# Block products for both token halves of the second layer, with adding transfers to the output

## The diff under test

All units of the second layer from `f = 1` on, in both halves, get the seven block products in the down-projection; `f = 0` has plain products in both halves (`light`). Both halves share the tiles of one hidden operand set (with a second buffer `h5` for S1 and S4 of half 1), and the sums are no longer kept in SBUF: ScalarE copies the first eight tiles of a unit from PSUM into `x_all[j]`, VectorE adds the last six, and the whole 1.5 MB of `x_all[j]` goes to the output in DRAM, stored by SyncE for `f = 0` and for later `f` by an adding DMA that GpSimd issues. Where before the bank was scaled by the probability, half 1 now multiplies the hidden values by broadcast rows `p_row[j]`, as half 0 did. ScalarE makes the high parts of the up weights of block `f + 1` in the units of half 1 (`split_w_hi`), where GpSimd made them. The output has one tensor, transposed for both halves. The diff is cut to its core.

```diff
-CHANGE = ((0, 0, 0, 2, 2, 2, 2), (0, 0, 0, 2, 2, 2, 2), (2, 2, 2, 2, 1, 1, 2), (0, 0, 1, 1, 1, 1, 1))
-
-PLAIN, HEAVY = (1, 2, 2, 2, 2, 2, 0), (2, 2, 0, 1, 2, 0, 2)
-
-TILES2 = [3, 4, 5, 0, 1, 2]
+CHANGE = ((0, 0, 0, 2, 2, 2, 2), (0, 0, 0, 2, 2, 2, 2), (2, 2, 2, 2, 2, 2, 2), (0, 0, 2, 2, 2, 2, 2))
+
+STEADY = (2, 2, 2, 2, 2, 2, 2)
...
-    return UNITS2[q - Q1][1] == 0 and q != Q1
+    return UNITS2[q - Q1][0] > 0
 
 
 def down_tiles(q):
 
-    return T1N if q == Q1 else PARTS if heavy(q) else T2N
+    return PARTS if heavy(q) else T1N
...
+            def store(q):
+                j = UNITS2[q - Q1][1]
+                sp.wait_ge(posted, down_first(q + 1))
+                sp.dma_start(out_t[j], x_all[j][:, :, :, :]).then_inc(stored[j], 16)
...
-            load_p(0)
+            load_p(0, 0)
+            load_p(0, 1)
             load_wd(D1 + 1)
-            for f in range(2, F2):
-                load_w(F1 + f)
+            load_w(F1 + 2)
+            store(Q1)
+            load_w(F1 + 3)
+            load_wd(D1 + 2)
+            for f in range(3, F2):
+                if f < F2 - 1:
+                    load_w(F1 + f + 1)
                 load_wd(D1 + f)
+                if f == 3:
+                    store(Q1 + 3)
                 if f % NE == 0:
-                    load_p(f // NE)
-            for parts, half, a in ((8, 0, 1), (10, 0, 0), (12, 1, 1), (14, 1, 0)):
-                sp.wait_ge(posted, down_first(NQ - 2) + parts)
-                c = slice(2 * half, 2 * half + 2)
-                sp.dma_start(out_t[:, c, a, :], x_all[0][:, c, a, :]).then_inc(stored, 16)
-            for i in range(T2N):
-                t = TILES2[i]
-
-                halves = 2 if i == T2N - 1 else 1
-                for half in range(halves):
-                    o = slice(DM // halves * half, DM // halves * (half + 1))
-                    sp.wait_ge(posted, down_first(NQ - 1) + i + half + 1)
-                    sp.dma_start(out[t][:, o], out_acc[:, t, o]).then_inc(stored, 16)
-            sp.wait_ge(stored, 16 * (4 + T2N + 1))
+                    load_p(f // NE, 0)
+                    load_p(f // NE, 1)
+            for j in range(J):
+                sp.wait_ge(stored[j], 16)
+                sp.wait_ge(added[j], 16 * (F2 - 2 - j + len(QUADRANTS)))
...
+            def add_parts(q):
+
+                f, j = UNITS2[q - Q1]
+                if f == 1 + j:
+                    pool.wait_ge(stored[j], 16)
+                else:
+                    pool.wait_ge(added[j], 16 * (f - 1 - j))
+                if f < F2 - 1:
+                    pool.wait_ge(posted, down_first(q + 1))
+                    nc.gpsimd.dma_start(out_t[j], x_all[j][:, :, :, :], accum_op=ALU.add,
+                                        max_dma_last_dim=6 * KB).then_inc(added[j], 16)
+                    return
+                for parts, half, a in QUADRANTS:
+                    pool.wait_ge(posted, down_first(q) + parts)
+                    c = slice(2 * half, 2 * half + 2)
+                    nc.gpsimd.dma_start(out_t[j][:, c, a, :], x_all[j][:, c, a, :], accum_op=ALU.add).then_inc(added[j], 16)
...
             split_wd_lo(D1 + 1)
-            for f in range(2, F2):
-                split_w(F1 + f)
-                split_wd(D1 + f)
+            split_w(F1 + 2)
+            sum_w(F1 + 3)
+            add_parts(Q1 + 1)
+            split_wd(D1 + 2)
+            split_w_lo(F1 + 3)
+            for f in range(3, F2):
+                split_wd_hi(D1 + f)
+                if f < F2 - 1:
+                    sum_w(F1 + f + 1)
+                add_parts(Q_OF[(F1 + f - 1, 0)])
+                split_wd_lo(D1 + f)
+                add_parts(Q_OF[(F1 + f - 1, 1)])
+                if f < F2 - 1:
+                    split_w_lo(F1 + f + 1)
+            for q in range(NQ - 2, NQ):
+                add_parts(q)
...
             def part2(q, i, n):
 
-                f, s = UNITS2[q - Q1][0], i % 2
+                (f, j), s = UNITS2[q - Q1], i % 2
                 d = D1 + f
                 _, xs, ws, first, _ = DOWNS[i // 2]
+                g = GROUP_OF[xs]
                 pe.wait_ge(wd_ready, wd_count(d, i // 2))
-                pe.wait_ge(hid_split[GROUP_OF[xs]], part_round(f) + 1)
+                if xs == "A22":
+                    pe.wait_ge(a22_split, part_round(q) - RP + 1)
+                else:
+                    pe.wait_ge(hid_split[g], part_round(q) + 1)
                 pe.wait_ge(posted, n - 1)
                 c = slice(P * s, P * s + P)
+                hi, lo, b = (h5_hi, h5_lo, HS[xs] - 5) if j and g == 3 else (h4_hi, h4_lo, HS[xs])
                 mm = three(bank[6 + s][:, 0:TB], wd4_hi[d % 2][:, WS2[ws], c], wd4_lo[d % 2][:, WS2[ws], c],
-                           h4_hi[:, HS[xs], :], h4_lo[:, HS[xs], :], first, True)
-                mm.then_inc(down_done, 1)
-
-            def tile2(q, i, n, half=0, halves=1):
-
-                d = D1 + UNITS2[q - Q1][0]
-                t = TILES2[i]
-                pe.wait_ge(wd_ready, wd_count(d, NP))
-                pe.wait_ge(h_ready, h_count(q) + (3 if t >= SPB else 4))
-                pe.wait_ge(posted, n - 1 + half)
-                o = slice(DM // halves * half, DM // halves * (half + 1))
-                for v in range(2):
-                    c = slice(CH * (t % SPB), CH * (t % SPB) + CH)
-                    mm = three(bank[6 + (n + half) % 2][:, o], h2_hi[:, v, t // SPB, c],
-                               h2_lo[v][t // SPB][:, c], wd2_hi[d % 2][:, v, o], wd2_lo[d % 2][:, v, o], v == 0, v == 1)
+                           hi[:, b, :], lo[:, b, :], first, True)
...
-                tiles = HEAVY if heavy(q) else PLAIN
-                unit(q, n=n, tiles=tiles)
-                n += sum(tiles)
-            last = DOWN1 + len(JOBS2) - 1
-            for m in range(n, last):
+                unit(q, n=n, tiles=STEADY)
+                n += sum(STEADY)
+            for m in range(n, DOWN1 + len(JOBS2)):
                 down2(m)
-            for half in range(2):
-                tile2(NQ - 1, T2N - 1, last, half, 2)
...
+            def a22_hi(q):
+                act.wait_ge(hid2_ready, inner_count(q) + 2)
+                if heavy(q - 1):
+                    act.wait_ge(down_done, down_first(q - 1) + 8)
+                elif q == Q1 + 3:
+                    act.wait_ge(down_done, down_first(q - 2) + 8)
+                nc.scalar.activation(h4_hi[:, HS["A22"], :], c22[:, 0, :], ACT.Copy).then_inc(a22_hi_ready, 1)
...
+            def post_part(q, first, last):
+                f, j = UNITS2[q - Q1]
+                for i in range(first, last):
+                    n, s = down_first(q) + i, i % 2
+                    _, _, _, _, (half, a) = DOWNS[i // 2]
+                    act.wait_ge(down_done, n + 1)
+                    if i == 0:
+                        act.wait_ge(posted, n)
+                        if f == 1 + j:
+                            act.wait_ge(stored[j], 16)
+                        else:
+                            act.wait_ge(added[j], 16 * (f - 1 - j))
+                    nc.scalar.activation(x_all[j][:, 2 * half + s, a, :], bank[6 + s][:, 0:TB], ACT.Copy).then_inc(posted, 1)
...
-            def unit_plain(q):
-                f, s = UNITS2[q - Q1][0], q % 2
+            def unit_heavy(q):
                 copy_up(q, "M1", m1)
-                hidden_hi4(f, 3)
+                hidden_hi4(q - 1, 2)
+                hidden_hi4(q - 1, 3)
+                f, j = UNITS2[q - Q1]
+                if j and f < F2 - 1:
+                    split_w_hi(F1 + f + 1)
                 copy_up(q, "M6", u2)
-                act.wait_ge(c11_ready, q + 1)
-                act.wait_ge(down_done, tiles_before(D1 + f - 1))
-                relu_hi(q, 0, 0, bank[3 * s + 2][:, 0:TB])
+                if q > Q1 + 4:
+                    post_part(q - 1, 0, 4)
                 copy_up(q, "M7", u3)
-                act.wait_ge(c22_ready, q + 1)
-                relu_hi(q, 1, 1, c22[:, 0, :])
-                act.wait_ge(up_done, up_count(q, "M4"))
-                relu_hi(q, 0, 1, bank[3 * s][:, 0:TB])
-                act.wait_ge(c12_ready, q + 1)
-                relu_hi(q, 1, 0, bank[3 * s + 1][:, 0:TB])
-
-            def unit_heavy(q):
-                f = UNITS2[q - Q1][0]
+                hidden_hi4(q, 0)
                 if q > Q1 + 4:
-                    copy_up(q, "M1", m1)
-                copy_up(q, "M6", u2)
-                hidden_hi4(f, 0)
-                copy_up(q, "M7", u3)
-                hidden_hi4(f, 2)
-                hidden_hi4(f, 1)
+                    post_part(q - 1, 4, 8)
+                a22_hi(q)
+                hidden_hi4(q, 1)
...
+            def post2(q, first, last):
+
+                j = UNITS2[q - Q1][1]
+                for i in range(first, last):
+                    n, s = down_first(q) + i, i % 2
+                    _, _, _, _, (half, a) = DOWNS[i // 2]
+                    dve.wait_ge(down_done, n + 1)
```

(173 more changed lines are left out.)

269 lines of the change are left out of this document (103 added, 166 removed).

## The computation

```python
def _moe_ref(x, w_gate, w_val, w_out, rms_g):
    rms = np.sqrt(np.mean(x * x, axis=-1, keepdims=True) + 1e-06)
    xn = x / rms * rms_g
    g = xn @ w_gate
    silu = g * (1.0 / (1.0 + np.exp(-g)))
    return silu * (xn @ w_val) @ w_out            # d_ff 1536

def _moe2_ref(x, domain_probs, w1, w2):           # x 1536x512, w1 4x512x1024, w2 4x1024x512
    p = domain_probs / (domain_probs.sum(-1, keepdims=True) + 1e-09)
    out = np.zeros((N, D), dtype=np.float32)
    for e in range(E):
        h = np.maximum(x @ w1[e], 0.0)
        out += p[:, e:e + 1] * (h @ w2[e])
    return out
```

## Where the time went without the edit

| | value |
|---|---|
| time, median of 3 | 821.48 us |
| profiled execution | 820.89 us, span 819.1 us |
| TensorE matmul busy | 807.5 us (99%), 4888 matmuls |
| VectorE busy | 662.9 us (81%) |
| ScalarE busy | 277.7 us (34%) |
| GpSimd busy | 579.7 us (71%) |
| 440 to 800 us (second layer): TensorE | 40.00 busy in each 40 us |
| 440 to 800 us: VectorE, ScalarE, GpSimd | 288 us (80%), 93 us (26%), 231 us (64%) |
| DMA, mean over the span | 55 GB/s |
| granted TensorE clock | full in every stretch |

### Profiler output for the unedited kernel

One profiled execution on the slowest core, in us unless ns is written; L12 is line 12 of the kernel. 1 busy time (PEld: TensorE's weight loads), 2 busy tenths in 40 slices (PEclk: granted clock), 3 DMA queues, 4 the chain that ended last, 5 costly groups with the idle time before them and its releaser, 6 DMA issues.

```text
span 819.1 us, 14051 instructions
## 1 busy us (share of the span) xinstructions
PE 807.5 (99%) x4888; PEld 769.1 (94%) x4888; DVE 662.9 (81%) x1104; ACT 277.7 (34%) x509; POOL 579.7 (71%) x646
## 2 busy tenths in 40 slices
PE   8999999999999999999999999999999999999998
PEld 8889999999999998998899999999999999999997
DVE  4799968888888869985877877977977887887876
ACT  3586643333333334641222222222222322322321
POOL 3899996959687848982998568568559559559500
PEclk9999999999999999999999999999999999999999
DMA  9812002100010101101002101101100111110004
GB/s 349 326 41 78 27 26 27 53 26 27 26 52 26 50 29 46 52 2 52 26 27 70 52 1 52 52 6 67 52 15 38 52 33 39 52 50 4 27 1 154
DMA packets 17347, 44.81 MB, mean 55 GB/s; under 512 B 4608, under 2 KB 7040, under 8 KB 17280
## 3 DMA queue, kind: packets, MB, share of 16 engines
q1 hardware_dynamic: 16992, 43.27, 15.1%
q10 hardware_dynamic: 288, 0.65, 0.2%
HBM read 40.76 MB, written 3.16 MB: 54 GB/s over the span
## 4 chain that ended last, share of the span: by engine, by line
PE 90%; DVE 5%; issue 2%; DMA 2%; SPq 1%; ACT 0%; DVEq 0%
PE bank L720 30%; PE bank L722 29%; PE bank L721 29%; DMA ring<-qkv 2%; DVE probs L1280 1%; PE bank L699 1%; DVE out_acc L1506 0%; DVE h_raw L1474 0%; DVE x_all L1300 0%; PE bank L649 0%; PE bank L669 0%; DVE wd_raw L1384 0%; DVE x_lo L352 0%; DVE x_sum L348 0%; DVE h_raw L1372 0%
## 5 line engine op out<-in xcount | busy, mean ns | idle before, releaser
L720 PE MATMUL bank<-x_hi,w_hi 128*128 128x384 f32 x784 | 263.5, 336 | 1.4 <-issue 0.7
L722 PE MATMUL bank<-x_lo,w_hi 128*128 128x384 f32 x784 | 262.5, 335 | 0.0
L721 PE MATMUL bank<-x_hi,w_lo 128*128 128x384 f32 x784 | 262.4, 335 | 0.0
L504 POOL TENSOR_TENSOR w_lo<-w_raw,w_hi 128x256 fp32r<-128x256 f32 x196 | 159.2, 848 | 4.7 <-ACT w_hi L914 2.6
L720 PEld LDWEIGHTS bank<-x_hi,w_hi 128*128 128x128 f32 x784 | 147.2, 188 | 6.4 <-issue 3.6
L721 PEld LDWEIGHTS bank<-x_hi,w_lo 128*128 128x128 f32 x784 | 147.2, 188 | 2.9
L722 PEld LDWEIGHTS bank<-x_lo,w_hi 128*128 128x128 f32 x784 | 147.2, 188 | 0.0
L515 POOL TENSOR_TENSOR wd_raw<-wd_raw 128x256 f32<-128x256 f32 x76 | 60.5, 817 | 119.7 <-DMA wd_raw<-wd 118.2
L720 PE MATMUL bank<-h_hi,wd_hi 128*128 128x384 f32 x398 | 134.3, 337 | 4.1 <-issue 1.7
L722 PE MATMUL bank<-h_lo,wd_hi 128*128 128x384 f32 x398 | 133.3, 335 | 0.0
L721 PE MATMUL bank<-h_hi,wd_lo 128*128 128x384 f32 x398 | 133.2, 335 | 0.0
(11 more groups left out here) (105 smaller groups left out, 1180.9 us busy)
## 6 DMA issues: line engine op xcount, KB each, us to landing
w_raw<-wu SPq DMA_DIRECT2D x28, 512.0 KB, 4.3
ring<-qkv SPq DMA_DIRECT2D x23, 512.0 KB, 9.2
wd_raw<-wd SPq DMA_DIRECT2D x22, 512.0 KB, 3.5
p_row<-p_rows SPq DMA_DIRECT2D x8, 192.0 KB, 4.8
out_t<-x_all SPq DMA_DIRECT2D x4, 384.0 KB, 2.4
out<-out_acc SPq DMA_DIRECT2D x5, 256.0 KB, 2.0
ring<-qkv ACTq DMA_DIRECT2D x1, 512.0 KB, 7.5
y_first<-t_y_decay SPq DMA_DIRECT2D x1, 256.0 KB, 8.2
```

The costliest lines, as they stand in the source:

```text
L504: nc.gpsimd.tensor_tensor(w_lo[c % 2][:, WS[ws], :, :], w_block(c, ws), w_hi[c % 2][:, WS[ws], :, :].bitcast(F32), ALU.subtract).then_inc( ...
L720: pe.matmul(dst, s_hi, m_hi, start=first, stop=False, skip_group_check=True)
L721: pe.matmul(dst, s_lo, m_hi, start=False, stop=False, skip_group_check=True)
L722: return pe.matmul(dst, s_hi, m_lo, start=False, stop=last, skip_group_check=True)
```

## A guess before measuring

TensorE was taken as the second layer's limit: 821.5 us, less 15 for cheaper matmuls, plus 3 for stalls and 3.5 at the end, gives 813; with the stall term possibly zero, 811 was likeliest, range 804 to 826.

## On the chip

New time over old: 1.1138, so slower.

The changed kernel took 914.5 us (median of 4, 913.16 to 916.61) against 821.3 us for the kernel before on the same chip: ratio 1.1138, 95% interval 1.1113 to 1.1163. It is 93 us slower. The profiled execution has a span of 913.6 us.

The account below looks back on a forecast made before the run.

Parts of the forecast that it names:

- TensorE's gain: Second layer's inner blocks: 168 short matmuls replace 126 short and 36 long, 30.15 to 29.16 us, about 15 us less over 15 blocks.
- VectorE's list: Second layer, each unit: VectorE's operations total 13.6 us, 93% of TensorE's 14.6 us, where it had 80%.
- stalls of TensorE: Waits for VectorE's postings in many second-layer units, some tenths of a us each, 3 us in all, possibly zero.
- The adding transfers: Output transfers of 1.5 MB a unit, estimated at 7 to 12 us, nearly or just fitting before their tile is reused.
- the 11 us of room: Time from GpSimd's issue of an adding transfer to the first posting that reuses its tile, about 11 us.
- the way that the prediction named as the strongest to the other side: Adding transfer 3 us beyond its window, or delaying GpSimd's weight splits: 2 us a block, 827 us; slower by over 0.2%: 0.15.
- The end: After the last half's products: about 2 us more idle time and a last adding store from GpSimd, 3.5 us together.

## Review

### Why the prediction was wrong

Forecast was 811 us, faster, in a range of 804 to 826; measured were 914.5 us. The main cause of the 93 us is that GpSimd, behind an adding transfer to the output, shut VectorE out of SBUF for whole runs of its weight subtractions, so that single VectorE operations with both inputs in SBUF took 3 to 7 us instead of 0.55 or 0.95 us, and TensorE stood still for up to 5.2 us and then ran for 5 us at half clock. One extra wait in each of these runs, with all other work kept, took the time from 914.5 to 874.4 us; moving the runs in time took it to 848.0 us with the same transfers.

**TensorE's gain.** The prediction took 0.99 us a block, 15 us in all, from replacing 36 long matmuls (512 columns) by 42 short ones (384). The cost of a short matmul at full clock was right: 0.174 us between starts after the change too. So was the price of a block before: ten blocks took 30.2 us each in the mean, by the distance of the same GpSimd operation, where 30.15 were reckoned. The remark that neither matmul's cost is proportional to its columns was wrong, 0.1736 us for 384 and 0.230 us for 512 being 0.452 and 0.449 ns a column; the sum does not use it. The gain never showed in a time. With GpSimd's runs moved in time TensorE did 215 to 224 matmuls in all but one stretch of 40 us, where the kernel before did 211 to 220, but a block of that moved kernel still took 30.66 us (from 601.07 to 631.73 us) and not 29.16: once a block, in 11 waits of up to 1.2 us from 440 to 816 us, TensorE waited for a posting.

**VectorE's list.** This is the step that failed. The prediction priced VectorE's work at 13.6 us a unit from mean durations before, with three operations at 0.79 us and two at 0.95 us, and foresaw stalls of TensorE of 3 us in all. Those means were taken where the kernel before had placed its operations with two SBUF operands: all but those that read the tile c22 fell into the 9 us or so in which GpSimd waited for weights. One block of the kernel before, GpSimd and then VectorE:

```profile
600.95 5.25 POOL L504 TENSOR_TENSOR w_lo<-w_raw,w_hi 128x256 fp32r<-128x256 f32 x7
615.56 2.95 POOL L515 TENSOR_TENSOR wd_raw<-wd_raw 128x256 f32<-128x256 f32 x4 [9.36 <-DMA wd_raw<-wd]
```

```profile
608.95 0.55 DVE L1474 TENSOR_TENSOR h_raw<-h_raw 128x384 f32<-128x384 f32 x1
...
614.49 0.95 DVE L1480 TENSOR_TENSOR h_lo<-h_raw,h_hi 128x768 fp32r<-128x768 f32 x1
```

After the change the list stretches over the whole unit and GpSimd's runs stand across it. The hidden sum S2, a subtraction of 384 columns with both inputs in SBUF, took 2.08 us in the mean and 6.09 us at most, the 768-element low parts 1.35 us instead of 0.95. VectorE was busy 36 of 40 us, and much of that was waiting, since the record of a held operation holds its wait too. The Trainium skill, SBUF — State Buffer, sections "SBUF: two separate sides" and "Who interferes with whom", states that a VectorE instruction with two SBUF inputs contends with a GpSimd instruction that reads SBUF, and that the one that comes second is blocked until the first has finished. The trace agrees on which operations are hit (postings, which read one input from PSUM, stayed at 554 ns) and, behind plain transfers, mostly on the amount (0.98 us instead of 0.55, though 2.84 us at most). Behind an adding transfer the blockade lasted to the end of a run of seven or eight instructions, 6.09 us, and there the measurement decides.

**Why it spread to TensorE.** The pause is a chain: S2 late, then the postings behind it in VectorE's order, then the matmul that needs their bank. From the end of the up product M3 to the posting that TensorE needs, the prediction counted 4.0 us of VectorE's work against the 4.2 us that TensorE had; a delay of 5.5 us in it had to come out on TensorE nearly whole (5.15 us). The half clock after the longest pauses added about 2.3 us, a term that the prediction lacked: 14 matmuls then started 0.32 us apart instead of 0.174. Such a pause and its slow matmuls are 7.5 us, and a block took 36.4 us (the distance of two transfers of one half, 608.42 to 644.83 us) where 29.16 were expected. ScalarE, which the prediction gave room, held TensorE too, 13.6 us in 8 waits for its copies from 500 to 880 us; it stood still itself for 86.9 us there until VectorE's sums came.

**The adding transfers.** The forecast of 7 to 12 us to landing held, 10.8 us were measured. In the changed kernel ScalarE waited for a landing once, 2.3 us, but that does not prove the 11 us of room, for its blocks were 7 us longer than foreseen. With one extra wait in each run, which took a block down to some 32 us, ScalarE waited 27.5 us in 11 waits for landings, and TensorE 28.5 us for ScalarE's copies; with the runs moved in time ScalarE did not wait for one. So the way that the prediction named as the strongest to the other side exists, but it was not what made this kernel slow. Its price was also wrong: 2 us in each of 15 blocks are 30 us, and 821.5 less the gain of 15 plus these 30 is 836.5 and not 827, and even that is far below what was measured. The harm came by another way than the two named, a transfer longer than its window or one that keeps GpSimd from its weight splits. GpSimd was not kept from its splits for long (TensorE waited 6.8 us for its down weights in all); instead its operations behind an adding transfer overlapped their records by 0.5 us each, and VectorE got no opening. With plain transfers of the same bytes, which leave out the adding, the kernel took 847.0 us (a single time), and with one wait in each run the records behind the wait shrank from 1.2 to 0.74 us and no hidden sum or low part took longer than 2.7 us. That the overlap is what keeps VectorE out fits both, but it is not shown and is not enough as a rule. In two places of the kernel with plain transfers a run with records of 0.75 us held VectorE throughout, where the VectorE operation had begun during the transfer's own record; in the changed kernel one of 5.40 us at 719.8 us was held by records of 0.81 to 0.86 us, and with the runs moved in time one of 6.02 us at 528.1 us by records of 0.81 us. What decides whether VectorE gets in between two of GpSimd's operations stays open.

**The end.** The prediction gave 3.5 us to it and it cost 16.8 us (from the last up product to the end 15.1 before, 31.9 us after). The last eight transfers, adding ones of 384 KB, take 6.6 us in the median to land, and GpSimd issues the last one late. The timeline of GpSimd in the changed kernel:

```profile
900.35 1.20 POOL L609 DMA_DIRECT2D out_t<-x_all  x1 [1.56 <-DVE x_all L1554]
907.42 1.23 POOL L609 DMA_DIRECT2D out_t<-x_all  x1 [5.87 <-issue]
```

The last posting was made at 900.2 us, the last transfer was issued at 907.4 us, with nothing but the issue itself to wait for, and the span ended at 913.6 us. With plain transfers the end took 21.2 us, and GpSimd stood idle for only 0.98 us before the last issue. So 10.7 of the 16.8 us hang on the adding, by that single run. What holds the last issue back is open.

**What the sum is now.** Of 94.5 us between the two spans (before and after) 16.8 lie at the end and 77.7 in the body, up to the last up product. The shut-out accounts for 47 us of the body with one wait in each run, although that brought in new waits for landings, and for 66 us with the runs moved. The remaining 12 us and the 15 us of gain can be followed in the trace of the kernel with the runs moved. TensorE's waits there from 440 to 816 us:

```profile
PE bank L775 <- DVE x_all L1555: 12.6, 11, 1.2
PE bank L775 <- ACT x_all L1081: 4.7, 1, 4.7
```

The first line is the wait for a posting once a block. The second belongs to the one operation that was still held, 6.02 us at 528.1 us, whose block took 36.42 us, some 6 us more than its neighbours. Why the postings are late in every block is open: VectorE's operations still wait for single operations of GpSimd (1.09 us instead of 0.55 for the low part made from c22), and an attempt to tell this from the length of VectorE's list, by leaving out most of four postings a unit, ended in a new collision at 910.4 us. That ScalarE took over the up weights' high parts was not run by itself; each takes 1.68 us, and no pause of TensorE above 0.4 us began in one.

### What to carry to other kernels

Durations of VectorE operations with two SBUF operands hold only for the place where they were measured: before adding or moving them, lay GpSimd's runs beside them and ask which operations meet. Where GpSimd issues an adding transfer and goes straight on with a run of its own, let its second operation wait for the first. An engine that looks busy may be held up by another, and the longest duration of its operations tells so at once where the mean hides it.

### What the runs showed of the hardware

- Behind an adding transfer GpSimd's subtractions of 256 columns were recorded with 1.13 to 1.20 us at starts 0.70 us apart (the run at 609.23 us), behind a plain one with 0.74 us at the same distance; a single wait for the first of them brings them back to 0.74 us.
- A VectorE subtraction of 384 columns with both inputs in SBUF was held for up to 8.3 us by such a run and the sums behind it, although it had begun 0.6 us before the run's first record, during the 1.2 us record of the transfer; behind a plain transfer two that began in its record were held for 5.55 and 6.39 us; scalar_tensor_tensor and tensor_tensor are held alike (6.13 and 6.09 us).
- After 5.15 us without a matmul TensorE did its next ones 0.32 us apart instead of 0.174, and from 622.6 us on it was back at 0.174 us; the mean granted clock from 617.29 to 625.00 us was 0.67.
- An adding transfer of 1.5 MB from SBUF to the output landed after 10.8 us, the plain one from the same engine after 5.8 us; for 384 KB it was 6.6 and 2.9 us.
